# Clustered attention with experts: the queries and keys of a head pair turned side by side

## The chip, the cores and the metric

The kernel runs on one core of a Trainium2 chip. The metric is the time of one execution on the device, in microseconds. Engines are named as the profile names them: PE (TensorE), with PEld for its weight loads, DVE (VectorE), ACT (ScalarE), POOL (GpSimd) and SP (SyncE), whose queue issues the DMAs here.

## The reference, cut to what matters

Attention over 2 x 8 heads of 768 tokens with 64 columns, masked by clusters; then a dense MLP and a routed MLP of 8 experts on its result. The change is in the attention alone.

```python
def _attn_ref(q, k, v, centroids) -> np.ndarray:
    B, H, S, D = q.shape
    scale = 1.0 / np.sqrt(D)
    ...
    q_assign = np.argmax(np.einsum('bhsd,hcd->bhsc', q_n, c_n), axis=-1)
    k_assign = np.argmax(np.einsum('bhsd,hcd->bhsc', k_n, c_n), axis=-1)
    mask = q_assign[:, :, :, None] == k_assign[:, :, None, :]
    scores = scale * np.matmul(q, k.transpose(0, 1, 3, 2))
    scores = np.where(mask, scores, -1000000000.0)
    scores = scores - np.max(scores, axis=-1, keepdims=True)
    attn = np.exp(scores)
    attn = attn / (np.sum(attn, axis=-1, keepdims=True) + 1e-09)
    return np.matmul(attn, v).astype(np.float32)
```

## The kernel before, in words

Three stages run one after the other: attention, the dense MLP, the experts. Every engine has its own program in each stage, and semaphores order them.

Attention works on 8 pairs of heads, p = 0 to 7; buffers alternate with b = p modulo 2, and e is the head in the pair. A float32 value is kept in two fp32r parts, high and low. For a head, `q1` has the high part of -q/8 (64 columns of the head, now on partitions) on its first 64 partitions and the low part on the other 64; `k1` has k's high part twice; `q2` has q's high part, `k2` k's low part, and both have 16 rows of cluster mask behind it. A score tile is then two accumulated matmuls for each half of 384 columns: `q1` with `k1` (128 partitions) and `q2` with `k2` (80 partitions).

The columns come onto partitions by turning (transposing) on TensorE. The DMAs write each head's tokens twice, side by side (`q_dup`, `k_dup`), so that six turns of 128 x 128 (`turn`, L476) give one head's columns on partitions 0 to 63 and again on 64 to 127. One such group of six is a unit "X": a pair has four, X0 to X3, for q and k of head 0, then q and k of head 1. Behind each group the `parts` of ScalarE (L238) copy the tile in PSUM to `q1` or `k1`, which rounds it to the high part, and then the `parts` of VectorE (L338, instructions at L343 and L347) subtract the high part from the tile in PSUM and write the low part. VectorE's wait is for ScalarE's copy. POOL's `copy_q` (L207) copies q's high part from `q1` to `q2` as soon as ScalarE has made it.

The other units that write a work tile are "S" (one block of 128 rows of scores), "L" (the logits of both heads of a pair against the centroids, 16 matmuls, which use `pair_c` tables made by POOL in `tables`, L194) and "R" (six turns of the reciprocals). There are two work tiles in PSUM, used by turns: unit after unit takes the other one, and waits until the tile's last unit is consumed (`free`, L464). Scores are consumed by VectorE's `clip` (L380), whose result ScalarE's exponential (L255) takes.

The order is written out by hand. A pair has two halves, e = 0 and 1, of 12 steps each; step (e, s) is named so below. At each step TensorE turns three blocks of probabilities (`turn_probs`, L519), which ScalarE copies at even steps and VectorE at odd steps (`block_out`, L232 and L387); each of these copies must be done before the turns two steps later. Then comes the step's unit: S at even steps; at odd steps what the table `WORK` (L110) gives; then, at odd steps, the product with v (`weigh_values`). The units X of pair p make q and k for pair p + 2, L of pair p is for pair p + 1. In pairs 6 and 7 there is nothing left for X to do. VectorE's cluster chain (`clusters`), which makes the mask from the logits, is spread over steps (0,1) to (0,6), and ScalarE writes the mask rows at (0,8), (0,9), (1,3) and (1,7). `START` (L111) lists the units of the beginning, where the pairs 0 and 1 are loaded and pair 0's first scores are made. Each engine takes its own instructions strictly in this order.

Of the kernel before, what the change touches and what calls it, by code (L numbers as in the profile page):

```python
# [35 lines left out]
def attention(nc, consts, q, k, v, centroids, xT):  # L36
# [3 lines left out]
    with ctx:  # L40
# [6 lines left out]
        def sem(name):  # L47
# [5 lines left out]
        q_dup = [sbuf(f"q_dup{b}", [P, 2 * NT, 2, D]) for b in range(2)]  # L53
        k_dup = [sbuf(f"k_dup{b}", [P, 2 * NT, 2, D]) for b in range(2)]
# [39 lines left out]
         dve_parts, q_copied, logits_ready, oh_step, masked, scores_ready, s_done, exp_done, eps_added,  # L94
# [4 lines left out]
                "turned", "act_parts", "dve_parts", "q_copied", "logits_ready", "oh_step", "masked",  # L99
                "scores_ready", "s_done", "exp_done", "eps_added", "recip_done", "recip_turned",  # L100
                "recip_copied", "pt_ready", "pt_act", "pt_dve", "pv_done", "normed", "waits_passed")]
        q_in = [[sem(f"q_in{b}{e}") for e in range(2)] for b in range(2)]
        k_in = [[sem(f"k_in{b}{e}") for e in range(2)] for b in range(2)]
# [38 lines left out]
        def _(sp):  # L142
            def load_qk(p, b, i, again):
                if again:
                    sp.wait_ge(turned, 4 * p - 4)
                for e in range(2):
                    one = slice(2 * i + e, 2 * i + e + 1) if isinstance(i, int) else bass.ds(2 * i + e, 1)
                    for src, dst, done in ((q, q_dup, q_in), (k, k_dup, k_in)):
                        tokens = src[b, one].rearrange("h (p t) d -> p (h t) d", p=P)
                        for side in range(2):  # L150
                            sp.dma_start(dst[b][:, NT * e:NT * e + NT, side, :], tokens).then_inc(done[b][e], 16)
# [23 lines left out]
        def _(pool):  # L175
# [8 lines left out]
            for t in [t for x in (q2, k2) for y in x for t in y]:  # L184
                pool.memset(t[64:96, :].bitcast(F32), 0.0).then_inc(pool_step, 1)
                n += 1
# [7 lines left out]
            def tables(p, i):  # L194
                pool.wait_ge(c_tables, 5)
                if later(p, 1):
                    pool.wait_ge(logits_ready, p)
                    own_instruction()
                cols = slice(0, 32) if isinstance(i, int) and i == 0 else bass.ds(32 * i, 32)
                for r, (t1, t2) in enumerate(((n_hh, n_l0), (c_hl, c_hh))):  # L200
                    for dst, src, rows in ((pair_c1, t1, P), (pair_c2, t2, D)):
                        out = dst[0:rows, :, :].rearrange("p r c -> p (r c)")[:, 320 * r:320 * r + 320]
                        out = out.rearrange("p (e c) -> p e c", e=2)[:, :, 0:C]
                        pool.tensor_copy(out, src[0:rows, cols].rearrange("p (e c) -> p e c", e=2)) \
# [12 lines left out]

            def pair(p, b, i, u):
# [3 lines left out]
                if not (isinstance(p, int) and p + 2 >= NPAIR):  # L222
                    copy_q(p + 2, b, 0)
                    copy_q(p + 2, b, 1)
# [5 lines left out]
        def _(act):  # L230
# [7 lines left out]
            def parts(p, b, x, tile):  # L238
                act.wait_ge(turned, 4 * p + x + 1)
                if x % 2 == 0:  # L240
                    copy(two(q1[b][x // 2][:]), tile, -(D ** -0.5)).then_inc(act_parts, 1)
                else:
                    copy(two(k1[b][x // 2][:]), tile).then_inc(act_parts, 1)

            def masks(p, b, e, side):
                act.wait_ge(oh_step, 7 * p + 7)
                if side == 0:
                    copy(q2[b][e][64:80, :], onehot_t[32 * e:32 * e + C, :]).then_inc(masked, 1)
                else:
                    act.activation(k2[b][e][64:80, :], onehot_t[64 + 32 * e:64 + 32 * e + C, :], ACT.Copy,  # L250
# [58 lines left out]
        def _(dve):  # L309
# [25 lines left out]
            dve.scalar_tensor_tensor(n_l0[0:D, :], ct[0:D, :], -1.0, c_hh[0:D, :].bitcast(F32), ALU.mult, ALU.add) \  # L335
                .then_inc(c_tables, 1)

            def parts(p, b, x, tile):  # L338
                e = x // 2
                dve.wait_ge(turned, 4 * p + x + 1)  # L340
                dve.wait_ge(act_parts, 4 * p + x + 1)
                if x % 2 == 0:
                    dve.scalar_tensor_tensor(two(q1[b][e][D:P, :]), tile[D:P, :, :], -(D ** -0.5),  # L343
                                             two(q1[b][e][D:P, :].bitcast(F32)), ALU.mult, ALU.subtract) \
                        .then_inc(dve_parts, 1)
                else:
                    dve.tensor_tensor(two(k2[b][e][0:D, :]), tile[0:D, :, :], two(k1[b][e][0:D, :]), ALU.subtract) \  # L347
# [937 lines left out]
```

## Time and profile before

| | us |
|---|---|
| median of 3 runs (lowest 926.09, highest 928.41) | 927.92 |
| the profiled execution, its own time | 927.23 |
| span of the profiled execution | 925.50 |
| PE busy, share of the span | 840.6, 91% |
| DVE | 403.7, 44% |
| ACT | 332.5, 36% |
| POOL | 70.5, 8% |

The span is from the first to the last instruction that the profile shows; the time of the execution is a little longer. Busy shares are means over the three stages. The attention takes the first 350 us; its last matmul on PE starts shortly before that.

### The profile page before, as it was taken

How to read it: one execution, taken by the hardware profiler on the slowest of the kernel's cores; microseconds unless marked ns; L12 is line 12 of the kernel's file. 1: busy time of each engine (PE TensorE's matmuls, PEld its weight loads, DVE VectorE, ACT ScalarE, POOL GpSimd, SP SyncE). 2: the span in 40 equal slices, each digit the busy share in tenths (PEclk: the TensorE clock that was granted, in tenths of full speed). 3: DMA queues.
4: the chain of work that ended last, by engine and by line, in shares of the span. 5: the costliest groups of instructions: out<-in, count | busy, mean ns of one | idle time of the engine just before them, and what ended most of it. 6: DMA issues, size and time to landing. Idle time of an engine off the chain costs nothing. (4 is left out here: it accounts for less than half of the span.)

```text
span 925.5 us, 11787 instructions
## 1 busy us (share of the span) xinstructions
PE 840.6 (91%) x3781; PEld 565.8 (61%) x3782; DVE 403.7 (44%) x745; ACT 332.5 (36%) x557; POOL 70.5 (8%) x159
## 2 busy tenths in 40 slices
PE   5599898988989996999999999997399999999996
PEld 4466565655656564888888888886244444444442
DVE  3566866767576766555443344334410101111110
ACT  3556656575665755443422242221011111111100
POOL 5000000000000000000000000000111212121211
PEclk9699999999999998999999999997599999999999
DMA  9501240303000004331100010003986835010100
GB/s 198 110 1 38 50 86 2 86 1 85 17 0 18 1 1 120 108 97 41 46 1 1 0 46 0 0 0 107 336 326 257 308 117 218 23 45 23 39 23 17
DMA packets 81093, 69.20 MB, mean 75 GB/s; under 512 B 53023, under 2 KB 63263, under 8 KB 81058
## 3 DMA queue, kind: packets, MB, share of 16 engines
q1 hardware_dynamic: 78338, 60.88, 21.9%
q0 software_dynamic: 2720, 7.87, 2.5%
q8 instruction: 20, 0.33, 0.2%
q14 instruction: 15, 0.12, 0.0%
HBM read 62.44 MB, written 7.34 MB: 75 GB/s over the span
## 5 line engine op out<-in xcount | busy, mean ns | idle before, releaser
L255 ACT ACTIVATE probs<-probs,low 128x768 f32<-128x768 f32 x96 | 90.0, 937 | 98.3 <-DVE probs L380 98.0
L519 PE MATMUL probs_turned_ps<-identity,probs 128*128 128x128 f32 x576 | 101.3, 287 | 19.5 <-DVE probs_t L387 8.9
L519 PEld LDWEIGHTS probs_turned_ps<-identity,probs 128*128 128x128 f32 x576 | 65.3, 142 | 86.5 <-issue 50.2
L1227 PE MATMUL y_ps<-weights,h_t 128*128 x256 | 114.1, 599 | 2.2 <-issue 2.2
L1209 PE MATMUL h_ps<-weights,xg_t 128*128 x256 | 114.9, 603 | 1.0 <-DVE xg_t L1156 1.0
L1165 DVE COPY h_t<-ht_ps 128x512 f32<-128x512 f32 x32 | 21.9, 685 | 214.0 <-PE ht_ps L1218 214.0
L380 DVE TENSOR_SCALAR_CACHE_REDUCE probs<-work_ps 128x768 f32<-128x768 f32 x96 | 91.6, 954 | 42.6 <-PE work_ps L459 41.2
L459 PE MATMUL work_ps<-k,q 128*128 128x384 f32 (+1 forms) x384 | 95.7, 373 | 12.1 <-ACT k L250 8.9
L719 ACT ACTIVATE act_f<-act_f,scale_bias 128x512 f32<-128x512 f32 x48 | 39.2, 816 | 165.2 <-DVE act_f L774 165.1
L1209 PEld LDWEIGHTS h_ps<-weights,xg_t 128*128 128x128 f32 x256 | 49.6, 194 | 63.5 <-issue 63.5
L459 PE MATMUL output_ps<-probs_t,v_raw 128*64 128x384 f32 x384 | 84.5, 519 | 0.0
L1227 PEld LDWEIGHTS y_ps<-weights,h_t 128*128 128x128 f32 x256 | 47.4, 190 | 59.4 <-issue 59.4
L802 PE MATMUL h_ps<-x_hi,w_hi 128*128 128x512 f32 x192 | 76.8, 400 | 7.3 <-DVE w_lo L733 7.3
L772 DVE TENSOR_SCALAR act_f<-h_ps 128x512 f32<-128x512 f32 x48 | 33.1, 689 | 106.5 <-PE h_ps L802 106.5
L459 PEld LDWEIGHTS work_ps<-k,q 128*128 128x128 f32 (+1 forms) x384 | 66.3, 199 | 15.4 <-DVE q L343 7.5
L802 PE MATMUL h_ps<-x_lo,w_hi 128*128 128x512 f32 x192 | 75.5, 393 | 0.0
L802 PE MATMUL h_ps<-x_hi,w_lo 128*128 128x512 f32 x192 | 75.4, 393 | 0.0
L814 PE MATMUL x_ps<-w_hi,act_hi 128*128 128x512 f32 x192 | 75.0, 391 | 0.0
L814 PE MATMUL x_ps<-w_hi,act_lo 128*128 128x512 f32 x192 | 74.8, 389 | 0.0
L814 PE MATMUL x_ps<-w_lo,act_hi 128*128 128x512 f32 x192 | 74.8, 389 | 0.0
L1052 ACT ACTIVATE h<-h_ps 128x512 f32<-128x512 f32 x32 | 19.1, 597 | 113.6 <-PE h_ps L1209 113.6
L1057 ACT ACTIVATE y<-y_ps,table 128x512 f32<-128x512 f32 x16 | 11.0, 687 | 130.7 <-PE y_ps L1227 130.7
(166 smaller groups left out, 1026.4 us busy)
## 6 DMA issues: line engine op xcount, KB each, us to landing
weights<-in_moe_w_dram SPq DMA_DIRECT2D x16, 2048.0 KB, 10.5
q_dup<-in_q_dram SPq DMA_DIRECT2D x32, 192.0 KB, 4.2
k_dup<-in_k_dram SPq DMA_DIRECT2D x32, 192.0 KB, 4.3
w_stage<-in_moe_w_in_dram SPq DMA_DIRECT2D x16, 256.0 KB, 2.8
w_stage<-in_moe_w_out_dram SPq DMA_DIRECT2D x16, 256.0 KB, 3.0
v_raw<-in_v_dram SPq DMA_DIRECT2D x8, 384.0 KB, 3.2
x_rows<-x SPq DMA_DIRECT2D x12, 256.0 KB, 2.4
xg<-x_rows,row_in POOLq DMA_INDIRECT x16, 3.8
```

The source lines that it names most:

```text
L255: act.activation(probs[e][:, t, :], probs[e][:, t, :], ACT.Exp, bias=low[e][:, t:t + 1], scale=-1.0, accum_out=sums[e][:, t:t + 1]).then_i ...
L380: dve.tensor_scalar(two(probs[e][:, t, :]), tile, -FLOOR, None, ALU.min, ALU.min, accum_out=low[e][:, t:t + 1]).then_inc(s_done, 1)
L459: return pe.matmul(out, lhsT, rhs, start=start, stop=stop)
L519: op = pe.transpose(pt[c][:, P * t:P * t + P], probs[e][:, 3 * c + t, P * block_no:P * block_no + P], identity[:])
L719: act.activation(act_f[:, f % 3, :], act_f[:, f % 3, :], ACT.Identity, bias=scale[:, 1:2], scale=scale[:, 0:1]).then_inc(act_done, 1)
L772: dve.tensor_scalar(act_f[:, f % 3, :], h_ps[f % 2][:], 0.0, None, ALU.max).then_inc(relued, 1)
L802: op = pe.matmul(h_ps[f % 2][:], w[:, f, 0, cols], x[:, a, :], start=a == 0 and (w, x) == (w_hi, x_hi), stop=a == KD - 1 and w is w_lo)
L814: op = pe.matmul(x2_ps[k][:], x[f % 3][:, rows], w[:, f, 1, :], start=f == 0 and (x, w) == (act_hi, w_hi), stop=f == NF - 1 and x is act_lo)
L1052: act.activation(h[half][:], h_ps[half][:], ACT.Relu).then_inc(relu_done, 1)
L1165: dve.tensor_copy(h_t[half][:], ht_ps[half][:]).then_inc(ht_copied, 1)
L1209: op = pe.matmul(h_ps[half][:], xg_t[x][:, a, :], weights[:, bass.ds(base + F2 * a + 512 * half, 512)], start=a == 0, stop=a == KD - 1)
L1227: op = pe.matmul(y_ps[x][:], h_t[f // 4][:, f % 4, :], weights[:, bass.ds(base + W1 + DM * f, DM)], start=f == 0, stop=f == KF - 1)
```

## The change

What it does:

- The DMAs write the two heads of a pair side by side (`q_raw`, `k_raw`), each once. One group of six turns then gives head 0's columns on partitions 0 to 63 and head 1's on 64 to 127. A pair has two units X, one for q and one for k, where it had four.
- Head 1's parts are stacked the other way round: its high parts are on partitions 64 to 127 of `q1` and its low parts on 0 to 63; `q2` and `k2` have their 64 rows above and the mask rows at 0 to 15, and its matmuls take all 128 partitions of them where they took 80.
- ScalarE's copy and VectorE's subtraction follow for head 0 and then for head 1, each on 64 partitions. ScalarE writes k's high part once; POOL copies it to the other half of `k1`. POOL now waits for each of its own copies.
- In `WORK` the groups stand at (0,11) for q and (1,5) for k; they stood at (0,7), (0,9), (1,1) and (1,5). `START` is rewritten likewise.
- The logits wait for POOL's four copies and six table instructions. `pair` on TensorE names the unit R as the last user of its tile.

```diff
-        q_dup = [sbuf(f"q_dup{b}", [P, 2 * NT, 2, D]) for b in range(2)]
-        k_dup = [sbuf(f"k_dup{b}", [P, 2 * NT, 2, D]) for b in range(2)]
+        q_raw = [sbuf(f"q_raw{b}", [P, NT, 2, D]) for b in range(2)]
+        k_raw = [sbuf(f"k_raw{b}", [P, NT, 2, D]) for b in range(2)]
...
-        WORK = {(0, 1): ("L", 0), (0, 5): ("R", 0), (0, 7): ("X", 0), (0, 9): ("X", 1),
-                (1, 1): ("X", 2), (1, 5): ("X", 3), (1, 9): ("R", 0)}
-        START = [("X", x, 0) for x in range(4)] + [("L", 0, 0), ("X", 0, 1), ("X", 1, 1), ("S", 0, 0), ("S", 1, 0),
-                 ("X", 2, 1), ("S", 2, 0), ("S", 3, 0), ("X", 3, 1), ("S", 4, 0), ("S", 5, 0)]
+        WORK = {(0, 1): ("L", 0), (0, 5): ("R", 0), (0, 11): ("X", 0), (1, 5): ("X", 1), (1, 9): ("R", 0)}
+        START = [("X", 0, 0), ("X", 1, 0), ("L", 0, 0), ("X", 0, 1), ("S", 0, 0), ("S", 1, 0), ("S", 2, 0),
+                 ("X", 1, 1), ("S", 3, 0), ("S", 4, 0), ("S", 5, 0)]
+        HI = [slice(D * e, D * e + D) for e in range(2)]
+        LO = [slice(D - D * e, P - D * e) for e in range(2)]
+        MASK = [slice(D - D * e, D - D * e + C) for e in range(2)]
+        ROWS = [slice(0, 80), slice(0, P)]
...
-            def copy_q(p, b, e):
-                pool.wait_ge(act_parts, 4 * p + 2 * e + 1)
-                own_instruction()
-                pool.tensor_copy(q2[b][e][0:D, :], q1[b][e][0:D, :]).then_inc(q_copied, 1)
-
-            copy_q(0, 0, 0)
-            copy_q(0, 0, 1)
+            def copy_parts(p, b, x):
+
+                for e in range(2):
+                    pool.wait_ge(act_parts, 4 * p + 2 * x + e + 1)
+                    own_instruction()
+                    if x == 0:
+                        pool.tensor_copy(q2[b][e][HI[e], :], q1[b][e][HI[e], :]).then_inc(copied, 1)
+                    else:
+                        pool.tensor_copy(k1[b][e][LO[e], :], k1[b][e][HI[e], :]).then_inc(copied, 1)
+                    pool.wait_ge(copied, 4 * p + 2 * x + e + 1)
+                    own_instruction()
+
+            copy_parts(0, 0, 0)
             tables(0, 0)
-            copy_q(1, 1, 0)
-            copy_q(1, 1, 1)
+            copy_parts(0, 0, 1)
+            copy_parts(1, 1, 0)
+            copy_parts(1, 1, 1)
...
             def parts(p, b, x, tile):
-                act.wait_ge(turned, 4 * p + x + 1)
-                if x % 2 == 0:
-                    copy(two(q1[b][x // 2][:]), tile, -(D ** -0.5)).then_inc(act_parts, 1)
-                else:
-                    copy(two(k1[b][x // 2][:]), tile).then_inc(act_parts, 1)
+                act.wait_ge(turned, 2 * p + x + 1)
+                for e in range(2):
+                    dst = (q1, k1)[x][b][e]
+                    copy(two(dst[HI[e], :]), tile[HI[e], :, :], (-(D ** -0.5), 1.0)[x]).then_inc(act_parts, 1)
...
             def parts(p, b, x, tile):
-                e = x // 2
-                dve.wait_ge(turned, 4 * p + x + 1)
-                dve.wait_ge(act_parts, 4 * p + x + 1)
...
+                for e in range(2):
+                    dve.wait_ge(act_parts, 4 * p + 2 * x + e + 1)
+                    if x == 0:
+                        dve.scalar_tensor_tensor(two(q1[b][e][LO[e], :]), tile[HI[e], :, :], -(D ** -0.5),
+                                                 two(q1[b][e][HI[e], :].bitcast(F32)), ALU.mult, ALU.subtract) \
+                            .then_inc(dve_parts, 1)
+                    else:
+                        dve.tensor_tensor(two(k2[b][e][HI[e], :]), tile[HI[e], :, :], two(k1[b][e][HI[e], :]),
+                                          ALU.subtract).then_inc(dve_parts, 1)
...
             def logits_of(p, b, tile):
-                pe.wait_ge(pair_c, 4 * p + 4)
-                pe.wait_ge(q_copied, 2 * p + 2)
+                pe.wait_ge(pair_c, 6 * p + 6)
+                pe.wait_ge(copied, 4 * p + 4)
                 pe.wait_ge(dve_parts, 4 * p + 4)
```

The order of instructions at three places follows; a name with two digits is a buffer's b and e, and q or k there is `q1`, `q2`, `k1` or `k2`. First TensorE in pair 0, before, from step (0,7) to (0,9):

```order
L519 MATMUL probs_turned_ps<-identity,probs 128x128 x3
L480 MATMUL work_ps<-identity,q_dup 128x128 x6
L459 MATMUL output_ps<-probs_t,v_raw 64x384 x2
L519 MATMUL probs_turned_ps<-identity,probs 128x128 x3
L459 MATMUL work_ps<-k_01,q_01 128x384 x4
L519 MATMUL probs_turned_ps<-identity,probs 128x128 x3
L480 MATMUL work_ps<-identity,k_dup 128x128 x6
L459 MATMUL output_ps<-probs_t,v_raw 64x384 x2
```

and now, from (0,10) to (1,1):

```order
L473 MATMUL work_ps<-k_01,q_01 128x384 x4
L534 MATMUL probs_turned_ps<-identity,probs 128x128 x3
L494 MATMUL work_ps<-identity,q_raw 128x128 x6
L473 MATMUL output_ps<-probs_t,v_raw 64x384 x2
L534 MATMUL probs_turned_ps<-identity,probs 128x128 x3
L473 MATMUL work_ps<-k_10,q_10 128x384 x4
L534 MATMUL probs_turned_ps<-identity,probs 128x128 x3
L473 MATMUL output_ps<-probs_t,v_raw 64x384 x2
```

The groups at (0,7), (0,9) and (1,1) are gone, and one, of q of both heads, stands at (0,11).

ScalarE around that group in pair 0, before, from (0,8), with the masks of (0,8) and (0,9) around a group's copy:

```order
L232 ACTIVATE q_10<-onehot_t 16x768
L232 ACTIVATE k_00<-work_ps 128x768
L250 ACTIVATE k_10<-onehot_t 16x768
L232 ACTIVATE probs_t<-probs_turned_ps 128x384
L255 ACTIVATE probs,sums<-probs,low 128x768
```

and now:

```order
L249 ACTIVATE q_10<-onehot_t 16x768
L266 ACTIVATE k_10<-onehot_t 16x768
L249 ACTIVATE probs_t<-probs_turned_ps 128x384
L271 ACTIVATE probs,sums<-probs,low 128x768
L249 ACTIVATE q_00<-work_ps 64x768
L249 ACTIVATE q_01<-work_ps 64x768
L249 ACTIVATE probs_t<-probs_turned_ps 128x384
```

Both copies of the group stand together, ahead of the copy of probabilities of (1,0).

POOL at the start, behind its memsets, before:

```order
L210 COPY q_00<-q_00 64x768
L210 COPY q_01<-q_01 64x768
L204 COPY pair_c<-n_hh 128x2x16
L204 COPY pair_c<-n_l 64x2x16
L204 COPY pair_c<-c_hl 128x2x16
L204 COPY pair_c<-c_hh 64x2x16
```

and now:

```order
L223 COPY q_00<-q_00 64x768
L223 COPY q_01<-q_01 64x768
L208 COPY pair_c<-n_hh 128x2x16
L212 COPY pair_c<-n_l 64x16 x2
L208 COPY pair_c<-c_hl 128x2x16
L212 COPY pair_c<-c_hh 64x16 x2
L225 COPY k_00<-k_00 64x768
L225 COPY k_01<-k_01 64x768
```

The two copies of k stand behind the tables, and the first logits wait for all of this.

## Rows read from the trace of the kernel before

**Rows 1.** The page: TensorE's busy time and the granted clock in 40 slices.

```profile
PE 840.6 (91%) x3781; PEld 565.8 (61%) x3782; DVE 403.7 (44%) x745; ACT 332.5 (36%) x557; POOL 70.5 (8%) x159
...
PEclk9699999999999998999999999997599999999999
```

**Rows 2.** Groups, 0 to 420 us: busy us, mean ns of one, idle before it.

```profile
L380 DVE TENSOR_SCALAR_CACHE_REDUCE probs<-work_ps 128x768 f32<-128x768 f32 x96 | 91.6, 954 | 42.6 <-PE work_ps L459 41.2
L387 DVE COPY probs_t<-probs_turned_ps 128x384 f32<-128x384 f32 x96 | 52.6, 548 | 5.6 <-PE probs_turned_ps L519 5.6
...
L343 DVE SCALAR_TENSOR_TENSOR q<-work_ps,q 64x768 fp32r<-64x768 f32 x16 | 15.4, 960 | 13.0 <-ACT q L232 12.8
...
L210 POOL CAST q<-q 64x768 fp32r<-64x768 f32 x16 | 13.1, 817 | 248.8 <-ACT q L232 248.6 <-POOL k L185 0.3
...
L232 ACT ACTIVATE q<-work_ps 128x768 fp32r<-128x768 f32 x16 | 12.7, 797 | 10.2 <-PE work_ps L480 10.1
```

**Rows 3.** Timeline, DVE: sums of (0,2) in pairs 3, 6; logits' transposes of pairs 4 to 6.

```profile
174.25 0.17 DVE L393 TENSOR_SCALAR sums_eps<-sums 128x6 f32<-128x6 f32 x1
...
212.52 0.98 DVE L357 STREAM_TRANSPOSE logits<-work_ps 128x768 f32<-128x768 f32 x1 [2.62 <-PE work_ps L459]
...
254.03 0.98 DVE L357 STREAM_TRANSPOSE logits<-work_ps 128x768 f32<-128x768 f32 x1 [2.61 <-PE work_ps L459]
...
294.33 0.98 DVE L357 STREAM_TRANSPOSE logits<-work_ps 128x768 f32<-128x768 f32 x1 [2.74 <-PE work_ps L459]
...
296.38 0.17 DVE L393 TENSOR_SCALAR sums_eps<-sums 128x6 f32<-128x6 f32 x1
```

**Rows 4.** Busy time by window; behind POOL: granted clock, DMA share, GB/s.

```profile
232.00:234.00 2.00, 2.00 (x9) 0.86 (x7) 0.53 (x2) 1.80 (x3) 0.01 (x1) 0.50 0.00 0
```

**Rows 5.** Timeline of pair 3, PE: turns at (0,9), (1,5), (1,10); X at (0,9).

```profile
183.00 0.55 PE L519 MATMUL probs_turned_ps<-identity,probs 128*128 128x128 f32 x3 [0.42 <-DVE probs_t L387]
...
183.99 0.87 PE L480 MATMUL work_ps<-identity,k_dup 128*128 128x128 f32 x6 [0.44 <-DVE q L343]
...
196.41 0.55 PE L519 MATMUL probs_turned_ps<-identity,probs 128*128 128x128 f32 x3 [0.17 <-DVE probs_t L387]
...
204.72 0.55 PE L519 MATMUL probs_turned_ps<-identity,probs 128*128 128x128 f32 x3
```

**Rows 6.** Timeline of pair 6: turns at (0,9), (1,0), (1,5), (1,10), engines around (0,11).

```profile
304.95 0.55 PE L519 MATMUL probs_turned_ps<-identity,probs 128*128 128x128 f32 x3 [1.58 <-DVE probs_t L387]
...
306.86 0.84 ACT L232 ACTIVATE q<-onehot_t 16x768 fp32r<-16x768 f32 x1
...
308.40 0.55 DVE L387 COPY probs_t<-probs_turned_ps 128x384 f32<-128x384 f32 x1
308.59 0.49 ACT L232 ACTIVATE probs_t<-probs_turned_ps 128x384 f32<-128x384 f32 x1
309.10 0.94 ACT L255 ACTIVATE probs<-probs,low 128x768 f32<-128x768 f32 x1
...
309.22 0.52 PE L519 MATMUL probs_turned_ps<-identity,probs 128*128 128x128 f32 x3 [0.62 <-ACT probs_t L232]
...
314.92 0.49 PE L519 MATMUL probs_turned_ps<-identity,probs 128*128 128x128 f32 x3
...
321.56 0.55 PE L519 MATMUL probs_turned_ps<-identity,probs 128*128 128x128 f32 x3
```

**Rows 7.** Timeline of the start.

```profile
10.24 0.82 POOL L210 CAST q<-q 64x768 fp32r<-64x768 f32 x1 [0.27 <-POOL k L185]
...
15.77 1.62 PE L459 MATMUL work_ps<-q,pair_c 128*128 128x384 f32 x4 [2.04 <-DVE k L347]
...
22.39 0.82 POOL L210 CAST q<-q 64x768 fp32r<-64x768 f32 x1 [8.04 <-ACT q L232]
22.43 1.19 DVE L363 TENSOR_TENSOR is_max<-logits,log_max 128x384 f32<-128x384 f32 x1
23.65 0.56 DVE L365 TENSOR_TENSOR is_max<-is_max,first 128x384 f32<-128x384 f32 x1
```

More of the change, by code:

```diff
@@ L143, in load_qk @@
             def load_qk(p, b, i, again):
[L144 to L151, printed above, removed]
+                for x, (src, dst, done) in enumerate(((q, q_raw, q_in), (k, k_raw, k_in))):
+                    if again:
+                        sp.wait_ge(turned, 2 * (p - 2) + x + 1)
+                    for e in range(2):
+                        one = slice(2 * i + e, 2 * i + e + 1) if isinstance(i, int) else bass.ds(2 * i + e, 1)
+                        sp.dma_start(dst[b][:, :, e, :], src[b, one].rearrange("h (p t) d -> p (h t) d", p=P))                             .then_inc(done[b], 16)
             def load_v(p, b, i, again):
@@ L183, in _ @@
             pool.wait_ge(pool_step, n)
-            for t in [t for x in (q2, k2) for y in x for t in y]:
-                pool.memset(t[64:96, :].bitcast(F32), 0.0).then_inc(pool_step, 1)
-                n += 1
+            for b in range(2):
+                for t in (q2, k2):
+                    pool.memset(t[b][0][D:96, :].bitcast(F32), 0.0).then_inc(pool_step, 1)
+                    pool.memset(t[b][1][0:D, :].bitcast(F32), 0.0).then_inc(pool_step, 1)
+                    n += 2
             pool.wait_ge(pool_step, n)
@@ L222, in pair @@
                 if not (isinstance(p, int) and p + 2 >= NPAIR):
-                    copy_q(p + 2, b, 0)
-                    copy_q(p + 2, b, 1)
+                    copy_parts(p + 2, b, 0)
+                    copy_parts(p + 2, b, 1)
                 return u
@@ L334, in _ @@
             dve.tensor_tensor(c_hl[D:P, :], ct[D:P, :], c_hh[D:P, :], ALU.subtract).then_inc(c_tables, 1)
-            dve.scalar_tensor_tensor(n_l0[0:D, :], ct[0:D, :], -1.0, c_hh[0:D, :].bitcast(F32), ALU.mult, ALU.add) \
-                .then_inc(c_tables, 1)
+            dve.scalar_tensor_tensor(n_l0[:], ct, -1.0, c_hh[:].bitcast(F32), ALU.mult, ALU.add).then_inc(c_tables, 1)
             def parts(p, b, x, tile):
-                e = x // 2
-                dve.wait_ge(turned, 4 * p + x + 1)
-                dve.wait_ge(act_parts, 4 * p + x + 1)
[L342 to L347, printed above, removed]
-                        .then_inc(dve_parts, 1)
+                for e in range(2):
+                    dve.wait_ge(act_parts, 4 * p + 2 * x + e + 1)
[6 more added lines that the diff above has]
+                                          ALU.subtract).then_inc(dve_parts, 1)
             def clusters(p, tile, steps):
@@ L492, in logits_of @@
                         mm(tile[:, c, :], pair_c1[:, r, :], x1[:, cols], r == 0, False)
-                        op = mm(tile[:, c, :], pair_c2[0:80, r, :], x2[0:80, cols], False, r == 3)
+                        rows = ROWS[r % 2]
+                        op = mm(tile[:, c, :], pair_c2[rows, r, :], x2[rows, cols], False, r == 3)
                 op.then_inc(logits_ready, 1)
@@ L554, in pair @@
                 used = [None, None]
-                used[u % 2] = ("S", 2 * p, NT - 2)
+                used[u % 2] = ("R", 2 * p - 1, 0) if later(p, 1) else ("S", 0, NT - 2)
                 used[1 - u % 2] = ("S", 2 * p, NT - 1)
```

35 lines of the change are left out of this document (20 added, 15 removed).

## The prediction

> **What bounds the kernel now.** I read the engines' busy times and the slices first: TensorE is busy 91% of the span, and the granted clock is full except in a few slices near the start [rows 1]. The change touches only the attention stage, so everything after about 350 us is left out. There I went by the groups for the price of one instruction [rows 2], then by VectorE's rows at the start of each pair, then by TensorE's rows inside a pair. VectorE's transpose of the logits opens each pair; its starts are 41.51 and then 40.30 us apart [rows 3]. So one pair takes 40.3 us, and the 1.2 us more is one short spell at 1.2 GHz: the clock was 0.50 in 232 to 234 us [rows 4]. Of the six pairs that this change can alter, two have such a spell (this one, and one in pair 2).
>
> What the change is worth is read by laying a pair with turns beside pair 6, which has none, since no head pair p + 2 is left. I cut both pairs at the same points. From VectorE's sum of step 2 to TensorE's first turn of probabilities of step (0,9): 8.75 us with the group at (0,7), 8.57 without, so that group costs 0.18; it sits where TensorE must wait for VectorE's cluster chain anyway (the 1.58 us in front of 304.95) [rows 3, 5, 6]. From (0,9) to (1,5): 13.41 against 9.97, so two groups cost 3.44. From (1,5) to (1,10): 8.31 against 6.64, one group, 1.67 [rows 5, 6]. **The four groups of a pair cost 5.29 us**, though six turns last 0.87: the rest is TensorE waiting for tiles and copies that the parts on ScalarE and VectorE hold up.
>
> **The change, part by part, in the loop (pairs 0 to 5).** Removed on TensorE: two of four groups, 1.7 us of turns a pair. Not removed: ScalarE still makes four copies of 0.80 us and VectorE four subtractions of 0.96 a pair [rows 2], since half the partitions don't shorten them (both already run on 64 partitions on VectorE at that price). But they now come in twos: behind one group ScalarE copies twice (1.6 us, or 1.5 where one starts a little ahead of the other's end) and VectorE subtracts twice (1.9 us), in order, ahead of the clip and of the probabilities' copy that TensorE waits for. So I replayed the two groups on pair 6's clock, with the durations of [rows 2, 6].
>
> Group q at (0,11). The turns fit behind 307.4 us and ahead of 309.22, where TensorE in pair 6 waits for ScalarE's copy at 308.59, held by the masks at 306.86: the turns are free. ScalarE is in the exponential of 309.10 until about 310.1; the copies end at 310.8 and 311.5, its copy of probabilities follows and ends at 311.9 instead of 310.5. VectorE, idle after its copy of 308.40, subtracts from 310.9 to 312.85, clips (1,0) to 313.8 and copies (1,1) to 314.3. The turn of probabilities of (1,3), one round of two steps (2.3 us) ahead of 314.92 in pair 6, waits for that copy: 314.4 instead of 312.6. **Cost 1.8 us.** All behind it moves by 1.8: (1,5) starts at 316.7, not 314.92.
>
> Group k at (1,5). Turns 317.05 to 317.85. ScalarE has a mask (0.84) and an exponential ahead, until 318.9; copies to 319.6 and 320.35. VectorE subtracts 319.7 to 321.6, normalizes (0.55), clips to 323.1 and copies (1,7) to 323.6. The score tile of (1,8) is free at 321.6, the turn of (1,9) starts at 323.7, that of (1,10) at 325.6. Pair 6 has 321.56, so both groups cost 4.04, the second 2.26 of it. **Saved per pair: 5.29 - 4.04 = 1.25; six pairs: 7.5 us**, of 15.9 that half the cost would be.
>
> The new POOL copies of k (two of 0.82 a pair) end around (1,7); the logits that need them come at the next pair's (0,1), over 8 us later, and the tables queued behind them need nothing sooner: nothing in the loop. If that cover were gone they would cost 1.6 us a pair. The DMAs are halved; the loads are issued most of a pair ahead of their turns, so: nothing, and nothing waits behind them on SP but the next v. The queue's two waits on turns are long past. Matmuls of the second head on 128 partitions instead of 80 keep their 384 columns, so I take them at nothing; the nearest case is the other matmul of each score, which has 128 partitions already. The new wait on recip_copied is one that the copy order on ScalarE fulfils already.
>
> **The start.** POOL becomes the one on the chain. Its first copy starts at 10.24 us, behind the memsets and 0.27 us of waiting for them [rows 7]. Then, with each own wait at 0.27: q copies to 12.15; the tables, four short instructions with waits and two without, to 14.6; the k copies, new, to 16.5. The logits start at 16.6 instead of 15.77: +0.85 [rows 7]. That the four turn groups of pair 0 became two doesn't help, since POOL started no earlier. Behind the logits VectorE's cluster chain sets the pace. One row shows a collision: POOL's q copy from 22.39 beside VectorE's product from 22.43, which took 1.19 us where the same takes 0.55 elsewhere (the next one in the same rows: 0.56) [rows 7]. Now two q copies follow each other there, and the second meets the next product: +0.6, with nothing and 0.82 as ends. Two groups less between logits and first block give back some of it: 0.75, between nothing and 1.7. Together **+0.7 us** (-0.85 to +1.7).
> The Trainium skill ("SBUF — State Buffer", section "Who interferes with whom") says that a VectorE instruction with two SBUF inputs and a GpSimd instruction that reads SBUF exclude each other for the whole instruction. By it the second collision would cost up to the copy's full 0.82 us, so 0.2 more in the sum. By that rule, the trace agrees in the row above, and the k copies of the loop would meet no such instruction: the two-input ones stand in the steps (0,3) to (0,6). The subtractions of q, with one input in PSUM, are released together with POOL's copy of the same q and kept 0.96 us [rows 2].
>
> **Sum:** 927.23 (the profiled execution; 925.50 is its span) - 7.5 + 0.7 = 920.4. The median of the runs lies 0.7 above the profiled one: **921.1 us**.
>
> **Rivals.**
> *B, the waits per group stay.* If a double group holds TensorE no longer than a single one, half of 5.29 goes: 15.9 us, less 0.7 at the start: 912.7. For it: on both steps other engines wait anyway. Against it: VectorE's 1.9 us behind ScalarE's copy can't be undone, as it works in order.
> *C, the clock.* One spell at 1.2 GHz cost 1.2 us in two of the six pairs. My replay puts the waits into larger pieces (1.8, 1.2 and 1.6 us), though not into more of them. If each of six pairs falls once, that is 4 x 1.2 = 4.8 more: 925.9.
> *D, slower: the two engines can't read one tile together.* Before, VectorE took a tile only after ScalarE was done with it; now ScalarE reads the second head's rows while VectorE reads the first's. No row shows such a pair. If they exclude each other, each group loses up to 0.96 us more, and from 0.63 more per group the pair is slower than now. With 0.8: 6 x (1.6 - 1.25) = +2.1, the start +0.7, and the longer waits would bring C's 4.8: 935.5; without the clock 930.7. Where: the first VectorE subtraction of each group.
> *E, the turns were hidden anyway.* The work of ScalarE and VectorE is unchanged; if the order of the steps is theirs alone, nothing is saved: 928.6 with the start. Against it: pair 6 runs 5.3 us shorter without the groups.
>
> **Chances and range.** Forecast (saving about 1.25 a pair, 917 to 924) 0.52; B and between B and the forecast 0.19; C 0.14; E 0.06; D 0.09. 0.3% is 2.8 us, about what a measurement of this kernel tells from no change, so faster means below 925.1. That holds for the forecast (but 0.02), for B, and for 0.05 of C: 0.74. Same: the rest of C, E and the 0.02: 0.17. Slower: D, 0.09. The range runs from B's 912.7 to just above C's 925.9: 912.5 to 926.5; outside stay D, most of E and the part of B with fewer spells at the low clock, 0.18.
>
> **What the changed profile would show.** Six turns at (0,11) and six at (1,5), 96 + 96 turns in all instead of 192. VectorE's transposes of logits 39.0 us apart in place of 40.3. From TensorE's turn of step (0,9) to that of (1,5) 11.75 us, from there to (1,10) 8.9, with the waits at (1,3) and (1,9) put down to VectorE's copy of probabilities. First subtraction 0.96 us beside ScalarE's second copy (D if near 1.7). Logits starting near 16.6 us, behind a POOL copy of k. I'm wrong in the main step if the pair takes under 38.3 (B) or over 40 us (C, D, E), and the clock's slices tell C from the others.

## The result and the profile after

The changed kernel took 921.83 us (median of 8 runs, 916.77 to 924.86); the kernel before, beside it on the same chip, 927.58 (8 runs, 923.90 to 929.07). The ratio is 0.9937, with a 95% interval of 0.9908 to 0.9967: 5.8 us less, 3.1 to 8.5. The profiled execution took 922.90 us with a span of 921.10, 4.3 us less than the one of before.

The page of the changed kernel, beside [rows 1]:

```profile
PE 828.1 (90%) x3685; PEld 554.9 (60%) x3686; DVE 404.6 (44%) x745; ACT 332.1 (36%) x557; POOL 88.2 (10%) x191
```

TensorE has 96 matmuls less: the six turns of 16 groups. VectorE and ScalarE have as many instructions as before, POOL 32 more. The turns of q and k were busy for 16.8 and 15.0 us (96 of each) and are now for 7.3 and 7.9 us (48 of each).

VectorE's transposes of logits, timeline, one for each pair from pair 0, and the sum of (0,2) in pair 5; they answer to [rows 3]:

```profile
52.21 0.98 DVE L371 STREAM_TRANSPOSE logits<-work_ps 128x768 f32<-128x768 f32 x1 [2.39 <-PE work_ps L473]
89.93 0.98 DVE L371 STREAM_TRANSPOSE logits<-work_ps 128x768 f32<-128x768 f32 x1 [2.74 <-PE work_ps L473]
129.00 0.98 DVE L371 STREAM_TRANSPOSE logits<-work_ps 128x768 f32<-128x768 f32 x1 [2.61 <-PE work_ps L473]
169.90 0.98 DVE L371 STREAM_TRANSPOSE logits<-work_ps 128x768 f32<-128x768 f32 x1 [2.61 <-PE work_ps L473]
210.70 0.98 DVE L371 STREAM_TRANSPOSE logits<-work_ps 128x768 f32<-128x768 f32 x1 [2.61 <-PE work_ps L473]
251.61 0.98 DVE L371 STREAM_TRANSPOSE logits<-work_ps 128x768 f32<-128x768 f32 x1 [2.61 <-PE work_ps L473]
253.63 0.17 DVE L407 TENSOR_SCALAR sums_eps<-sums 128x6 f32<-128x6 f32 x1
290.85 0.98 DVE L371 STREAM_TRANSPOSE logits<-work_ps 128x768 f32<-128x768 f32 x1 [2.74 <-PE work_ps L473]
```

A pair takes 39.07 or 39.24 us (pairs 1 and 5), 0.9 and 1.1 less than the 40.0 and 40.3 of before, and 40.8 to 40.9 in pairs 2, 3 and 4. Each of these three has a short spell at 1.2 GHz; one of them, by window, columns as in [rows 4]:

```profile
200.00:202.00 2.00, 2.00 (x10) 1.14 (x8) 0.72 (x3) 1.97 (x3) 0.10 (x1) 0.50 0.00 0
```

TensorE in pair 5, at the same cuts as [rows 5, 6]: turns of (0,9), the group at (0,11), the turns of (1,2), (1,3) and (1,5), the group at (1,5), the turns of (1,9) and (1,10):

```profile
262.38 0.55 PE L534 MATMUL probs_turned_ps<-identity,probs 128*128 128x128 f32 x3 [1.59 <-DVE probs_t L401]
...
265.07 0.82 PE L494 MATMUL work_ps<-identity,q_raw 128*128 128x128 f32 x6
...
269.66 0.55 PE L534 MATMUL probs_turned_ps<-identity,probs 128*128 128x128 f32 x3 [0.64 <-ACT probs_t L249]
...
271.76 0.55 PE L534 MATMUL probs_turned_ps<-identity,probs 128*128 128x128 f32 x3 [0.50 <-DVE probs_t L401]
...
274.14 0.49 PE L534 MATMUL probs_turned_ps<-identity,probs 128*128 128x128 f32 x3
274.46 0.82 PE L494 MATMUL work_ps<-identity,k_raw 128*128 128x128 f32 x6
...
281.15 0.55 PE L534 MATMUL probs_turned_ps<-identity,probs 128*128 128x128 f32 x3 [1.09 <-DVE probs_t L401]
...
283.08 0.55 PE L534 MATMUL probs_turned_ps<-identity,probs 128*128 128x128 f32 x3
```

From (0,9) to (1,5) 11.76 us, from there to (1,10) 8.94. TensorE runs on past the group at once (no wait between 265.07 and the next turns) and pays later: three steps behind the group of q, at (1,2), where it waits 0.64 us for ScalarE's copy of probabilities, and four steps behind, at (1,3), 0.50 us for VectorE's; and four steps behind the group of k, at (1,9), 1.09 us for VectorE's.

What it pays for is seen on VectorE in pair 1, timeline. VectorE idles until ScalarE's first copy, subtracts for both heads, and only then clips and copies:

```profile
105.61 1.62 ACT L249 ACTIVATE q<-work_ps 64x768 fp32r<-64x768 f32 x2
...
106.44 1.94 DVE L357 SCALAR_TENSOR_TENSOR q<-work_ps,q 64x768 fp32r<-64x768 f32 x2 [1.92 <-ACT q L249]
...
108.41 0.96 DVE L394 TENSOR_SCALAR_CACHE_REDUCE probs<-work_ps 128x768 f32<-128x768 f32 x1
...
109.29 0.55 DVE L401 COPY probs_t<-probs_turned_ps 128x384 f32<-128x384 f32 x1
...
109.90 0.55 PE L534 MATMUL probs_turned_ps<-identity,probs 128*128 128x128 f32 x3 [0.50 <-DVE probs_t L401]
```

VectorE now waits for ScalarE's copy once for two subtractions. Groups, 0 to 420 us: k's subtractions before (q's are in [rows 2], with 13.0 us of waiting), then q's and k's now:

```profile
L347 DVE TENSOR_TENSOR k<-work_ps,k 64x768 fp32r<-64x768 f32 x16 | 15.2, 949 | 27.2 <-ACT k L232 27.2
...
L357 DVE SCALAR_TENSOR_TENSOR q<-work_ps,q 64x768 fp32r<-64x768 f32 x16 | 15.3, 955 | 13.0 <-ACT q L249 12.7
L361 DVE TENSOR_TENSOR k<-work_ps,k 64x768 fp32r<-64x768 f32 x16 | 15.3, 955 | 10.1 <-ACT k L249 9.9
```

The subtractions take as long as before; VectorE's idle time ahead of them fell from 40.2 to 23.1 us.

The start, timeline, beside [rows 7]:

```profile
10.94 0.82 POOL L223 CAST q<-q 64x768 fp32r<-64x768 f32 x1 [0.27 <-ACT k L249]
...
17.00 1.62 PE L473 MATMUL work_ps<-q,pair_c 128*128 128x384 f32 x4 [6.97 <-POOL k L225]
...
24.14 0.82 POOL L223 CAST q<-q 64x768 fp32r<-64x768 f32 x1 [7.41 <-ACT q L249]
24.18 1.19 DVE L377 TENSOR_TENSOR is_max<-logits,log_max 128x384 f32<-128x384 f32 x1
25.23 0.84 POOL L223 CAST q<-q 64x768 fp32r<-64x768 f32 x1 [0.26 <-POOL q L223]
25.41 1.06 DVE L379 TENSOR_TENSOR is_max<-is_max,first 128x384 f32<-128x384 f32 x1
```

POOL now releases the first logits, as forecast, and two of VectorE's products are held up, by 0.63 and 0.50 us; before, one was, by 0.63.

Where the 4.3 us of this profile come from: the start is 0.2 us later at the logits of pair 1 (52.01 us before). Pairs 0, 1 and 5 give 0.95, 0.93 and 1.06. Pairs 2, 3 and 4 give 0.63, -0.49 and 0.60, since three of them have a spell where two had. That is 3.5 us less at pair 6 (290.85 against 294.33). The rest, 0.8, arises behind it, where the two kernels differ only in the last pairs, and it can't be put down to the change: from these logits to the end of the span it was 630.3 us here and 631.2 before, but 630.4 and 634.1 in a second profile of each.

### The profile page after: what moved, and what is told of

Same layout as the page of the kernel before. It is cut to its first block and busy times, and to the rows that moved or that the text cites. A ratio compares the mean times of both kernels' runs of the same rounds, so it can differ in the third digit from the quotient of the medians.

```text
span 921.1 us, 11629 instructions
## 1 busy us (share of the span) xinstructions
PE 828.1 (90%) x3685; PEld 554.9 (60%) x3686; DVE 404.6 (44%) x745; ACT 332.1 (36%) x557; POOL 88.2 (10%) x191
```

## The experiments

All are edits of the changed kernel unless said otherwise. A ratio is to the kernel before, run on the same chip beside them; the changed kernel's own is 0.9937.

**The turns twice.**

```diff
-                for t in range(NT):
+                for t in [t for _ in range(2) for t in range(NT)]:
```

> The changed kernel, with each group of six turns of q and k issued twice (12 turns per group, the same result); 96 + 96 turns more on TensorE, 0.75 us more per group at full clock. Theory (the group costs TensorE time through the work behind it on ScalarE and VectorE, the turns themselves are covered): in the loop TensorE waits less by what it turns more; the distance from TensorE's turn of step (0,9) to that of (1,5) stays within 0.3 us of 11.76, and from there to (1,10) within 0.3 of 8.94; the whole kernel is slower by at most 3 us (the doubled turns at the start, at the low clock) and could gain where the engine's fewer pauses keep the clock up. Rival (turns lie on the path): 0.75 more per group, 1.5 a pair, 9 us more in six pairs and 2 to 3 at the start, about 933.

Measured: 920.03 us (4 runs), ratio 0.989 (0.9864 to 0.9917): not slower than the changed kernel. (The expectation counts 96 + 96 more turns; it is 48 + 48.) Pairs of 39.24 and 39.35 us. TensorE, pair 5: the turns of (0,9) and (1,5), the doubled group, and (1,10):

```profile
256.92 0.55 PE L534 MATMUL probs_turned_ps<-identity,probs 128*128 128x128 f32 x3 [1.58 <-DVE probs_t L401]
...
268.67 0.49 PE L534 MATMUL probs_turned_ps<-identity,probs 128*128 128x128 f32 x3
269.00 1.47 PE L494 MATMUL work_ps<-identity,k_raw 128*128 128x128 f32 x12
...
277.60 0.55 PE L534 MATMUL probs_turned_ps<-identity,probs 128*128 128x128 f32 x3
```

11.75 and 8.93 us: the same distances to 0.01, with twice the turns. The turns are covered. None of the spells of the loop occurred in this profile; against that, the rest of the span behind pair 6's logits was 633.0 us, 2.7 more than in the changed kernel's, so the distances tell more here than the time of the whole.

**The turns twice in the kernel before** (in the loop only, the same edit in its `turn`).

> The kernel before, with each of the four groups' turns issued twice in the loop (not at the start): 3.0 us of turns a pair more. Theory (in the kernel before, too, turns were covered for the most part, and what its four groups cost was the waiting for the work behind them; so the change's gain is the four places with one copy and one subtraction each becoming two places, not the turns it saves): a pair grows by 0.3 to 1.2 us, mostly at (1,1), where TensorE had the least slack behind the group (0.17 us), 2 to 7 us in all. Rival (turns were on the path there): 3.0 us a pair, 18 us in all, about 946.

Measured: 927.39 us (10 runs) beside 928.62, ratio 0.9992 (0.9978 to 1.0006). VectorE's transposes of logits in pairs 5 and 6:

```profile
254.50 0.98 DVE L357 STREAM_TRANSPOSE logits<-work_ps 128x768 f32<-128x768 f32 x1 [2.61 <-PE work_ps L459]
...
295.02 0.98 DVE L357 STREAM_TRANSPOSE logits<-work_ps 128x768 f32<-128x768 f32 x1 [2.74 <-PE work_ps L459]
```

40.52 us where it was 40.30, and 40.32 in pair 1 where it was 40.00: four groups of 1.47 to 1.53 us instead of 0.82 to 0.87, so some 2.6 us of turns more, cost 0.2 to 0.3, even less than expected. (The time of the whole doesn't show this cost: this profile has no spell in pairs 0 to 5, where those of the kernel before have two.) So the turns that the change removes had cost nearly nothing. By exclusion its gain comes from the work behind the groups; no run took that work alone out of the kernel before.

**One more subtraction for the second head.**

```diff
+        spare = [sbuf(f"spare{x}", [P, S], F32R) for x in range(2)]
...
                 for e in range(2):
                     dve.wait_ge(act_parts, 4 * p + 2 * x + e + 1)
+                    if e == 1:
+                        src = (q1, k1)[x][b][e][HI[e], :].bitcast(F32)
+                        dve.tensor_tensor(two(spare[x][HI[e], :]), tile[HI[e], :, :], two(src), ALU.subtract)
```

> The changed kernel, with one more subtraction of 64 x 768 (0.96 us) for the second head in every group on VectorE, written to a spare tile. Theory (VectorE's in-order work behind the group is what TensorE waits for): each group costs 0.96 more, so (0,9) to (1,5) is 12.7 us instead of 11.76 and (1,5) to (1,10) 9.9 instead of 8.94, 1.9 us a pair and 11.5 in six pairs, 934 with the start. Rival (VectorE has slack here, and ScalarE or the turns set the pace): under 0.3 us per group, under 926.

Measured: 939.41 us (4 runs), ratio 1.0117 (1.0094 to 1.0140). In pair 0, on TensorE:

```profile
61.75 0.55 PE L538 MATMUL probs_turned_ps<-identity,probs 128*128 128x128 f32 x3 [0.69 <-DVE probs_t L405]
...
74.48 0.49 PE L538 MATMUL probs_turned_ps<-identity,probs 128*128 128x128 f32 x3
...
84.30 0.55 PE L538 MATMUL probs_turned_ps<-identity,probs 128*128 128x128 f32 x3
```

12.73 and 9.82 us: 0.96 on VectorE is 0.9 to 1.0 on TensorE at both places, as the theory says. By the ratios the whole lost some 17 us, where twelve groups at 0.9 to 1.0 are 11. Five pairs of this profile have spells at 1.2 GHz where three of the changed kernel's had one, which explains a part: the profiled execution itself lost 13.8 us (936.70 against 922.90). The rest stays open.

**One more copy on ScalarE.**

```diff
+        spare = [sbuf(f"spare{x}", [P, S]) for x in range(2)]
...
                     dst = (q1, k1)[x][b][e]
+                    if e == 1:
+                        copy(two(spare[x][HI[e], :]), tile[HI[e], :, :])
```

> The changed kernel, with one more copy of 64 x 768 on ScalarE (to a spare tile) ahead of the second head's copy in every group. Theory (VectorE's first subtraction covers part of ScalarE's second copy): VectorE's second subtraction starts 0.4 to 0.5 us later, not the full 0.73 between two of ScalarE's starts; the pair grows by 0.8 to 1.2 us (0.5 per group), 5 to 7 us in all. Rival (ScalarE sets the pace): 0.75 or more per group, 1.5 us or more a pair, over 9 us in all.

Measured: 929.44 us (10 runs) beside 927.32, ratio 1.0026 (1.0005 to 1.0048). Pair 5 took 40.34 us (258.06 to 298.40), 1.1 more than 39.24: 0.55 per group, less than the 0.73 that ScalarE was held. VectorE waited 0.58 us between its two subtractions, where it had not waited, close to the theory's 0.4 to 0.5:

```profile
276.28 0.96 DVE L360 SCALAR_TENSOR_TENSOR q<-work_ps,q 64x768 fp32r<-64x768 f32 x1 [0.58 <-ACT q L250]
```

By the ratios the whole lost some 8 us, of which the groups are 6.6; this profile has four spells in the loop where the changed kernel's had three.

**The q group at (1,1).**

```diff
-        WORK = {(0, 1): ("L", 0), (0, 5): ("R", 0), (0, 11): ("X", 0), (1, 5): ("X", 1), (1, 9): ("R", 0)}
+        WORK = {(0, 1): ("L", 0), (0, 5): ("R", 0), (1, 1): ("X", 0), (1, 5): ("X", 1), (1, 9): ("R", 0)}
```

> The changed kernel, with the group of q at step (1,1) instead of (0,11). Theory (the cost is that of VectorE's two subtractions in front of a copy that TensorE waits for, worked out by the same replay): VectorE clips (1,0) and copies (1,1) on time, then waits for ScalarE until about 2.9 us after the turn of (1,1), subtracts for 1.9 us, and its copy of (1,3) comes about 2.1 us late instead of 1.8: the distance (0,9) to (1,5) is 12.0 to 12.3 us instead of 11.76, a pair 39.4 to 39.9 us, 2 to 3 us more in all. Rival (the wait on ScalarE's masks at (1,0) is what costs, and the group is cheaper away from it): (0,9) to (1,5) under 11.5 us and a pair under 39.0.

Measured: 923.85 us (10 runs), ratio 0.9967 (0.9948 to 0.9987). From (0,9) to (1,5) 12.16 us in pair 1, as worked out, but 12.38 or 12.39 in pairs 2 to 5, above the expected range. TensorE in pair 3, turns of (0,9), (1,5) and (1,10):

```profile
181.42 0.55 PE L534 MATMUL probs_turned_ps<-identity,probs 128*128 128x128 f32 x3 [1.58 <-DVE probs_t L401]
...
193.81 0.55 PE L534 MATMUL probs_turned_ps<-identity,probs 128*128 128x128 f32 x3 [0.98 <-DVE probs_t L401]
...
202.86 0.55 PE L534 MATMUL probs_turned_ps<-identity,probs 128*128 128x128 f32 x3
```

A pair took 39.7 us (pair 1) and 40.0 to 40.1, with no spell in pairs 1 to 5; the replay had stopped at 39.9, and the group of k behind costs 0.1 to 0.2 more as well. This says more than that the replay works. The kernel has two groups a pair here too, and in pairs 1, 3 and 5 it saves only 0.3 us against the kernel before (40.00, 40.31 and 40.30), where the changed kernel saves 0.9 to 1.1. So about two thirds of the gain hangs on where the group of q stands, and not on the number of groups alone. Whether single-head groups at other steps would have gained as well was not tried.

**Another order on POOL at the start.**

```diff
+            def clear(b, n):
...
-            copy_parts(0, 0, 0)
             tables(0, 0)
+            copy_parts(0, 0, 0)
             copy_parts(0, 0, 1)
+            n = clear(1, n)
```

> The changed kernel, with another order on POOL at the start: it clears only the mask rows of the even buffers first, then makes the tables of pair 0, then its four copies of parts, and only then clears the odd buffers. Theory (POOL alone holds the first logits at 17.0 us): they start at 13.8 to 14.2 us, when VectorE's subtractions end at 13.05 and POOL's last copy at about 13.8; VectorE's first transpose of logits comes near 19.5 instead of 22.58, and the kernel gains 2 to 3 us, 919. Rival (clock and later chain take it back, as they did with the 2.3 us of delay at 30 us that had shrunk to 0.2 at 52 us): the logits start early, but the transpose of pair 1's logits is still within 0.7 us of 52.21 and the time the same within 1 us.

Measured: 916.26 us (4 runs), ratio 0.9883 (0.9838 to 0.9929). Its first logits on TensorE, released by POOL's last copy, and the transpose of pair 1's logits:

```profile
14.16 1.62 PE L477 MATMUL work_ps<-q,pair_c 128*128 128x384 f32 x4 [4.10 <-POOL k L228]
...
48.95 0.98 DVE L375 STREAM_TRANSPOSE logits<-work_ps 128x768 f32<-128x768 f32 x1 [2.89 <-PE work_ps L477]
```

The logits start 2.8 us earlier and pair 1's are transposed 3.3 us earlier: nothing is taken back. In all three profiles with this order that transpose starts at 48.95 to 49.54 us, in the eight without it at 51.47 to 53.92. So POOL's chain had cost the changed kernel about 3 us there. In the time of the whole the gain is likely, but not clear of the noise: the interval overlaps that of the changed kernel (0.9908 to 0.9967). Put together with turns doubled in the loop:

> The version with POOL's early tables, and in the loop, not at the start, each group's turns issued twice. Theory (the turns are covered, and the spells come by themselves): pairs as long as with single turns, 39.2 to 39.4 us, the first logits near 14.2, the time within 2 us of the early tables' 916.3. Rival 1 (a busier TensorE keeps the clock up): never a spell in pairs 1 to 5, and the time 2 to 5 us below it. Rival 2 (turns cost): pairs 0.5 us or more longer.

Measured: 915.63 us (4 runs), ratio 0.9891 (0.9855 to 0.9926), pairs of 39.24 and 39.35 us: the turns stay free, and a busier TensorE gains nothing that shows over the early tables alone.

**POOL's copies of k twice** (each preceded by one to a spare tile).

> The changed kernel, with each of POOL's copies of k preceded by another one of the same size to a spare tile, 1.6 us more POOL work a pair. Theory (covered in the loop, on the path at the start): pairs keep their lengths (39.1 to 39.3 us without a spell at the low clock), VectorE's instructions keep their durations, the first logits start at 18.6 instead of 17.0. The time is 0 to 2 us more. Rival (POOL's reads hinder VectorE or the tables come late): pairs grow by 0.5 us or more, 3 us or more in all on top of the start.

Measured: 922.93 us (8 runs), ratio 0.9944 (0.9916 to 0.9973). The first logits started at 18.54 us; pair 5 took 39.25 us (250.13 to 289.38). In the loop POOL's copies are covered.

**VectorE's late copies first.** From the last experiments I took it that TensorE waits for the copies behind the subtractions, and that these could simply go ahead of the clips.

```diff
+                turns = not (isinstance(p, int) and p + 2 >= NPAIR)
...
-                        if kind == "S":
+                        if kind == "S" and turns and (e, step) in ((1, 0), (1, 6)):
+                            held = (n + 1, 1 - e, x, tile)
+                        elif kind == "S":
                             clip(n + 1, 1 - e, x, tile)
                         if step % 2 == 1:
                             block_out(n, step)
+                            if held:
+                                clip(*held)
+                                held = None
...
-                        if step in (3, 5) and later(n, 1):
+                        if step in (3, 7 if e == 1 and turns else 5) and later(n, 1):
```

> The changed kernel; on VectorE, in pairs with groups, the copies of probabilities of (1,1) and (1,7), for which TensorE waits behind the two subtractions, are taken ahead of the clips of (1,0) and (1,6), and the normalization of (1,5) goes behind (1,7). Theory (TensorE waits for what stands behind the subtractions on VectorE, not for the subtractions as such): behind q the wait at (1,3) shrinks by 0.5 to 0.65 us, until the scores of (1,2) are done; behind k the one at (1,9) by 0.8 to 1.2; pairs of 37.5 to 38.0 us instead of 39.1 to 39.35, 8 to 10 us in all. Rival (the score tile, free only behind both subtractions, is the bound): pairs shorter by under 0.5 us, under 3 us in all.

Measured: 919.62 us (4 runs), ratio 0.9919 (0.9888 to 0.9951), but pairs of 39.17 and 39.26 us: only 0.1 less. The timeline of pair 1 shows why: the turn of (1,3), then VectorE's held clip, ScalarE's exponential of it, ScalarE's copy of (1,2) and the turn of (1,4):

```profile
107.88 0.56 DVE L401 COPY probs_t<-probs_turned_ps 128x384 f32<-128x384 f32 x1
...
108.35 0.95 DVE L394 TENSOR_SCALAR_CACHE_REDUCE probs<-work_ps 128x768 f32<-128x768 f32 x1
108.72 0.49 PE L540 MATMUL probs_turned_ps<-identity,probs 128*128 128x128 f32 x3
...
109.35 0.94 ACT L271 ACTIVATE probs<-probs,low 128x768 f32<-128x768 f32 x1 [2.13 <-DVE probs L394]
...
110.28 0.47 ACT L249 ACTIVATE probs_t<-probs_turned_ps 128x384 f32<-128x384 f32 x1
...
110.81 0.55 PE L540 MATMUL probs_turned_ps<-identity,probs 128*128 128x128 f32 x3 [0.79 <-ACT probs_t L249]
```

The wait at (1,3) is gone, and one of 0.79 us at (1,4) stands in its place: the clip is late, ScalarE takes its exponential ahead of its own copy, and that copy is late. In all, (0,9) to (1,5) took 11.91 us instead of 11.76, and (1,5) to (1,10) 8.71 instead of 8.94. The theory named one path where there are two of nearly the same length. The rival had the size right (under 0.5 us a pair), but named the score tile, and the wait shown is for ScalarE's copy. With both edits:

> Both together: POOL's early tables and VectorE's copies first. Theory: the gains add up, since one lies ahead of 50 us and the other in the loop: 906 to 908, and 8 to 10 us below the early tables alone (916.3). Rival (one takes the other's place): above 912.

Measured: 917.54 us (6 runs), ratio 0.9893 (0.9869 to 0.9918). Not better than the early tables alone (0.9883).

**Both kernels once more, for their clocks.**

> The changed kernel once more, unchanged, for its profile. Theory (the short spells at 1.2 GHz in the loop are not set by the program: the same loop had three in one profile and none in another): pairs without a spell last 39.1 to 39.4 us again, pairs with one 1.5 to 1.7 more, but their number needn't be three. Rival (the program sets them): again spells in pairs 2, 3 and 4, and in no other.

Measured: 921.27 us, one run. Spells at 1.2 GHz in pairs 0, 2 and 3, no longer in pair 4:

```profile
130.44 0.98 DVE L371 STREAM_TRANSPOSE logits<-work_ps 128x768 f32<-128x768 f32 x1 [2.61 <-PE work_ps L473]
169.85 0.98 DVE L371 STREAM_TRANSPOSE logits<-work_ps 128x768 f32<-128x768 f32 x1 [2.61 <-PE work_ps L473]
210.53 0.98 DVE L371 STREAM_TRANSPOSE logits<-work_ps 128x768 f32<-128x768 f32 x1 [2.61 <-PE work_ps L473]
```

Pair 3 took 40.68 us with its spell, pair 2 only 39.41: its spell (0.50 in 144 to 146 us) fell where TensorE waits for VectorE anyway. The theory said 1.5 to 1.7 for each, and that was too simple.

> The kernel before once more, unchanged, for its profile. Theory (spells at 1.2 GHz come by themselves, in both kernels): pairs without one 40.0 to 40.4 us again, and other pairs than 2 and 4 may have one. Rival: again pairs 2 and 4 and no other.

Measured: 927.88 us, one run. Pairs of 40.0 and 40.3 us, and spells again in pairs 2 and 4 (41.5 us each), with one more in pair 6. For the kernel before, the rival holds but for pair 6; for the changed one it fell.

## Why the prediction was right, and where it was off

The forecast was 921.1 us, the median 921.83, and the sign and the range were right. That the two lie 0.7 us apart is in part luck. For the profiled execution the sum gave 920.4, and it took 922.90: the loop gained 1.5 us less than forecast, and three spells of 1.6 us in place of two of 1.1 took 2.3 more, while the start cost 0.5 less and 0.8 came from behind. And the median of the runs, taken to lie 0.7 above the profiled one, lay 1.1 below. Point by point:

- *The turns at (0,11) are free.* Shown: doubled, they change neither of the two distances.
- *The cost of the double groups, 1.8 and 2.26 us.* Measured against pair 6's distances in [rows 6]: 11.76 - 9.97 = 1.79 and 8.94 - 6.64 = 2.30. The replay held to 0.05 us, and the experiments on VectorE and ScalarE show that both engines' parts are on the path. It did not name the wait of 0.64 us for ScalarE's copy at (1,2). What it replaced: the groups of (0,9) and (1,1) had cost 3.44 together, so q's group saves 1.65, while k's costs 0.63 more than the single one did.
- *The cost of the four groups before, 5.29 us: mis-sized by 0.18.* I had put 0.18 us down to the group at (0,7), because pair 6 was that much shorter up to (0,9). The changed kernel has no group there and still takes 8.75 us in pair 5 (253.63 to 262.38). And the kernel before shows it by itself, in pair 1, which has the group at (0,7): its sum of step 2 and its turn of (0,9):

```profile
92.72 0.17 DVE L393 TENSOR_SCALAR sums_eps<-sums 128x6 f32<-128x6 f32 x1
...
101.29 0.55 PE L519 MATMUL probs_turned_ps<-identity,probs 128*128 128x128 f32 x3 [0.43 <-DVE probs_t L387]
```

That is 8.57 us, as in pair 6. So pairs 1 and 6 are shorter than pair 3 at this place in both kernels, with a group or without, and the group had cost nothing. Saved per pair: 1.02 by these cuts, 0.93 to 1.06 by the transposes, instead of 1.25; six pairs about 6.0 us, not 7.5. This is the one step of the sum whose error the runs settle.
- *The start, +0.7 us.* The chain over POOL was as forecast, but two of its sizes were not. POOL's first copy started at 10.94 us, 0.7 later, since its memsets now start 0.78 us apart where four had taken 2.84. The logits started at 17.00, not 16.6, so 1.23 later than before and not 0.85. And what was given back was more than 0.75: at pair 1's logits only +0.2 was left in this profile. How much of that is the kernel stays open: the kernel before had these logits transposed at 52.01 us in one profile and at 49.62 in the other, in which four matmuls of the first logits took 0.86 to 0.94 us instead of up to 1.62. That POOL's chain is worth about 3 us was shown by shortening it.
- *Rival C, a spell in every pair.* It happened in part: three spells instead of two in the first profile, none in pairs 1 to 5 of seven others with the changed loop or nearly so. Against those, the 4.3 us of the profiled execution are made up of 6.0 saved, 0.2 lost at the start, 2.3 lost to the clock, and 0.8 gained behind, which no run explains.
- *Rival D.* Refuted in the rows: two subtractions take 1.94 us, the first of them beside ScalarE's second copy, 0.97 each.
- *The second head's matmuls on 128 partitions are free.* Right: in pair 6, which has no group in either kernel, (0,9) to (1,5) takes 9.98 us where it was 9.97, and (1,5) to (1,10) 6.51 where it was 6.64.
- *Rival B and E.* Both fell with the pairs' length. But E was nearer to the truth than I gave it: the turns were hidden in the kernel before, and what was saved is the engines' waiting for each other behind the groups.
- Two slips: the granted clock is low not only near the start but also in two slices at about 650 us [rows 1], which lie behind the attention and change nothing here; and I forecast "96 + 96 turns in all"; it is 48 + 48.

The rule quoted from the Trainium skill ("SBUF — State Buffer", section "Who interferes with whom") held in direction: the second POOL copy met the next product. Its cost was 0.50 us, less than the copy's full 0.82 us. The copy had started 0.18 us ahead, so 0.64 were left of it; of the first copy 0.78 were left, and it cost 0.63. Both times the product was held up for 0.14 or 0.15 us less than what was left of the copy.

## What to carry to other kernels

A step that an engine waits for is best priced by laying one trip of the loop beside one that lacks it, cut at the same points; but compare with more than one trip, since trips may differ by themselves: pair 1 of the kernel before would have shown that one of the four groups was free. Ask of a removed instruction whether doubling it would cost anything: here some 2.6 us of turns a pair cost 0.2 to 0.3. Ask also what a removed group's place was worth: with the group of q two steps later, two thirds of the loop's gain were gone. When two in-order engines feed each other, moving a late instruction ahead on one shows the path through the other: look for the second one before counting the gain. And when work moves to a quiet engine, look at the start, where it isn't quiet: reordering POOL's first 14 us had pair 1 start 3 us earlier, half of the loop's gain, and the versions with it have the lowest medians here (915.6 to 917.5 us), though their intervals overlap those of the others.

## What the runs showed of the hardware that I had not expected

- In the loop TensorE's clock fell to 1.2 GHz for 3 to 4 us at a time, in the changed kernel in other pairs of another execution of the same program: pairs 2, 3 and 4, then 0, 2 and 3. In the kernel before it was pairs 2 and 4 both times. A spell cost 0.9 to 1.6 us in these four profiles where TensorE was the engine that others waited for, and 0.1 where it was waiting itself. Waiting of TensorE alone does not tell where it falls: in the kernel before it was busy for 0.75 us of 146 to 148 us, ahead of a fall at 149, and for 0.78 us of 188 to 190 us, behind which none came. None occurred in the loop of the three kernels with doubled turns, but five others had none either in pairs 1 to 5, so that a busier engine keeps the clock is not shown.
- A POOL copy and a VectorE product with two inputs in SBUF hold each other up, in either order: with early tables VectorE's product at 21.34 us kept its 0.56, and POOL's copy at 21.40 took 1.18 instead of 0.82. Here too it was held up for 0.14 us less than the 0.50 that were left of the product.

```profile
21.34 0.56 DVE L381 TENSOR_TENSOR is_max<-logits,log_max 128x384 f32<-128x384 f32 x1
21.40 1.18 POOL L226 CAST q<-q 64x768 fp32r<-64x768 f32 x1 [4.26 <-ACT q L253]
```

- ScalarE and VectorE read different partitions of one PSUM tile at the same time with no loss: 1.62 us for the two copies and 1.94 for the two subtractions, twice the 0.80 and 0.96 of one by itself, though ScalarE's second copy and VectorE's first subtraction overlap.
